# Clustered attention with two mixing layers: the counts test and the zeroing operations placed behind a slot's first row maximum

**Profiler page.** The page is one execution under the profiler, slowest core; times in us unless marked ns, Lnnn a source line. Parts: engine busy times, 40 slices in busy tenths (PEclk is TensorE's granted clock), DMA queues, the critical chain, the costliest instruction groups (busy, mean ns, idle before and its releaser), DMA issues.

```text
span 681.9 us, 10280 instructions
## 1 busy us (share of the span) xinstructions
PE 654.1 (96%) x3591; PEld 592.5 (87%) x3591; DVE 406.8 (60%) x738; ACT 331.1 (49%) x666; POOL 277.5 (41%) x201
## 2 busy tenths in 40 slices
PE   6789999999999999999999999999899999999998
PEld 2467787778777877889999999998799999999998
DVE  4855878788888788964853534415357378244040
ACT  4557777778686878772452614424121333033030
POOL 7767665666666567000000000599343594000000
PEclk9899999999999999999999999999899999999999
DMA  8352634527160604040000000440000020000000
GB/s 235 89 144 60 149 100 110 139 71 184 25 162 14 149 17 137 6 151 1 0 0 0 0 0 1 139 138 1 1 0 1 1 93 0 24 36 25 35 36 36
DMA packets 30475, 42.84 MB, mean 63 GB/s; under 512 B 15328, under 2 KB 18144, under 8 KB 30432
## 3 DMA queue, kind: packets, MB, share of 16 engines
q1 hardware_dynamic: 30432, 42.28, 22.1%
HBM read 22.61 MB, written 3.15 MB: 38 GB/s over the span
## 4 chain that ended last, share of the span: by engine, by line
PE 79%; DVE 7%; issue 4%; POOL 3%; POOLq 3%; ACT 2%; DMA 1%; DVEq 0%; SPq 0%; ACTq 0%
PE ps_v L1138 8%; PE ps_x L1247 7%; PE ps_x L1248 7%; PE ps_x L1249 7%; PE ps_s L1247 6%; PE ps_s L1249 6%; PE ps_s L1248 6%; PE ps_v L1249 5%; PE ps_v L1247 5%; PE ps_v L1248 5%; PE ps_s L1114 4%; PE ps_x L1090 4%; PE ps_s L1115 4%; DVE halfmax L1476 2%; PE ps_v L1131 2%
## 5 line engine op out<-in xcount | busy, mean ns | idle before, releaser
L1476 DVE TENSOR_REDUCE halfmax<-ps_x 128x1 f32<-128x384 f32 x186 | 101.2, 553 | 46.3 <-PE ps_x L1090 44.4
L642 POOL TENSOR_TENSOR plo<-whole,phi 128x768 fp32r<-128x768 f32 x42 | 76.6, 1824 | 56.0 <-ACT phi L801 54.5
L1090 PE MATMUL ps_x<-k,q 128*128 128x384 f32 (+1 forms) x186 | 89.0, 481 | 6.9 <-DVE halfmax L1476 3.7
L1138 PE MATMUL ps_v<-probs,vones 128*128 128x384 f32 x200 | 79.9, 486 | 0.1
L1114 PE MATMUL ps_s<-q,k 128*128 128x384 f32 x192 | 69.0, 359 | 0.6 <-ACT phi L801 0.6
L514 POOL TENSOR_SCALAR t1h<-stage 128x1536 fp32r<-128x1536 f32 x1 | 1.5, 1473 | 161.0 <-PE ps_x L1249 161.0
L1115 PE MATMUL ps_s<-q,k 97*128 97x384 f32 (+1 forms) x192 | 64.8, 338 | 0.0
L1090 PEld LDWEIGHTS ps_x<-k,q 128*128 128x128 f32 (+1 forms) x186 | 35.5, 191 | 24.9 <-DVE halfmax L1476 8.2
L800 ACT ACTIVATE whole<-ps_s 128x384 f32<-128x384 f32 x84 | 41.7, 496 | 28.3 <-PE ps_s L1115 27.4
L803 ACT ACTIVATE probs<-ps_s 128x384 f32<-128x384 f32 x100 | 43.9, 496 | 19.9 <-PE ps_s L1115 19.4
L1701 DVE TENSOR_TENSOR xt<-xt,ps_x 128x384 f32<-128x384 f32 x16 | 8.9, 554 | 68.4 <-PE ps_x L1249 68.4
(11 more groups left out here) (344 smaller groups left out, 1862.4 us busy)
## 6 DMA issues: line engine op xcount, KB each, us to landing
k<-kh SPq DMA_DIRECT2D x28, 192.0 KB, 3.3
q<-qh SPq DMA_DIRECT2D x28, 192.0 KB, 3.6
qraw<-in_q_t SPq DMA_DIRECT2D x8, 384.0 KB, 4.6
kraw<-in_k_t SPq DMA_DIRECT2D x8, 384.0 KB, 5.2
vones<-in_v SPq DMA_DIRECT2D x16, 192.0 KB, 4.2
stage<-in_w_ch SPq DMA_DIRECT2D x4, 768.0 KB, 5.4
out_t<-xt SPq DMA_DIRECT2D x16, 192.0 KB, 1.9
k<-kl SPq DMA_DIRECT2D x14, 192.0 KB, 3.9
```

The lines of the kernel that those rows point to most:

```text
L642: pool.tensor_tensor(plo[k % 2][:, :], whole[k % 2][:, :], f32(phi[k % 2][:, :]), ALU.subtract).then_inc(plo_done, 1)
L1090: pe.matmul(rough_bank(q, n), q1[i][h][r, t * P:(t + 1) * P], k1[i][h][r, half * HALF:(half + 1) * HALF], start=True, stop=True).then_inc( ...
L1138: mm = pe.matmul(dst, vones[i][h][:, c, :], whole_probs(n, cut)[:, cols], start=(c == 0), stop=(c == KC - 1))
L1476: dve.tensor_reduce(halfmax[:, n // 2, n % 2:n % 2 + 1], rough_bank(q, n), AX.X, ALU.max).then_inc(halfmax_ready, 1)
```

**Timings so far.**

| what | value |
|---|---|
| median of 3 runs | 682.72 us (682.36 to 683.5) |
| profiled execution, its own time | 683.75 us |
| its span in the trace | 681.9 us |
| TensorE matmuls busy | 654.1 us (96%) |
| VectorE busy | 406.8 us (60%) |
| ScalarE busy | 331.1 us (49%) |
| GpSimd busy | 277.5 us (41%) |

**Reference program.**

```python
q_assign = np.argmax(np.einsum('bhsd,hcd->bhsc', q_n, c_n), axis=-1)   # B, H, S, D = 2, 8, 768, 64
k_assign = np.argmax(np.einsum('bhsd,hcd->bhsc', k_n, c_n), axis=-1)   # 16 clusters
mask = q_assign[:, :, :, None] == k_assign[:, :, None, :]
scores = scale * np.matmul(q, k.transpose(0, 1, 3, 2))
scores = np.where(mask, scores, -1000000000.0)
scores = scores - np.max(scores, axis=-1, keepdims=True)
attn = np.exp(scores)
attn = attn / (np.sum(attn, axis=-1, keepdims=True) + 1e-09)
return np.matmul(attn, v).astype(np.float32)
```

**Patch.** The counts test moves on VectorE from the end of slot 5 to the place behind the first row maximum of slot 6. The two zeroing operations move from the ends of slots 7 and 8 to the places behind the first row maxima of slots 8 and 9. On TensorE the second spread product moves from the middle of slot 8, ahead of the value products, to the end of slot 8. Nothing is added or taken away. In `between(n, u)`, n is the slot and u the place in it; the lines stand in the order in which they are issued.

```diff
@@ TensorE, step()
                 if front and n == KC - 1:
                     masks(q + 1)
-                if front and n == 8:
-                    spread(q + 1, 1)
                 if isinstance(p, int) and p == 0 and n == 0:
                     between(3)
...
                     between(3 + half)
-                if front and n == 7:
-                    spread(q + 1, 0)
+                if front and n in (7, 8):
+                    spread(q + 1, n - 7)
@@ VectorE, step(), between(n, u)
-                if front and (n, u) == (5, 2):
+                if front and (n, u) == (KC, 0):
                     has_keys(r)
                 if front and (n, u) in ZERO_AT:
                     zero_lonely(r, i, ZERO_AT.index((n, u)))
...
         DIVIDE_AT = ((2, 0), (4, 1), (7, 0), (9, 0), (10, 0), (11, 2))
         CHOOSE_AT = (((1, 2), (2, 0), (3, 0), (3, 1), (3, 2)), (), ((3, 0), (3, 1), (3, 2), (4, 0), (4, 1)))
-        ZERO_AT = ((7, 2), (8, 2))
+        ZERO_AT = ((8, 0), (9, 0))
```

**Effect.** Run time went up by 0.58%.

The changed kernel took 689.5 us (median of 19 runs, 686.86 to 691.04); the kernel before, 684.69 us over 19 runs taken beside it and earlier (682.36 to 688.37). The ratio is 1.0058, with a 95% interval of 1.0042 to 1.0075: at 684.69 us that is +4.0 us (2.9 to 5.1). The medians lie 4.8 us apart; the ratio agrees with that of the means of the 19 runs. The kernel is slower, by an amount clear of the scatter but well under 2%.

The account below looks back on a forecast made before the run. The prediction took TensorE to bound the attention part. A cost of 3.7 us less a saving of 0.7 us gave +3.0 us; it forecast 685.8 us, range 684.2 to 687.2 us, with chance 0.87 of slower.

Parts of the forecast that it names:

- the base: Time of the kernel before, to which the predicted +3.0 us was added: 682.72 us, median of three runs.
- the saving: Second spread product at the end of slot 8: finds the first zeroing long done, saving about 0.7 us.
- The cost of the wait: Slot 10 transposes, steps 1 to 5: TensorE idles about 0.7 us each for the second zeroing, 3.7 us in all.
- None of it taken back later: After the slot 10 transposes: the +3.0 us stays whole, since the following waits start from TensorE's own products.
- The counts test: On VectorE: moves by about half a slot, into time in which VectorE idles; put at nothing.
- The clock as a rival: Rival in a follow-up: TensorE's lower clock makes the difference, at least +2.5 us remaining with zeroing first; no chance given.

**Why the prediction was right in its mechanism and wrong in its number.**

The prediction said that TensorE would wait for the second zeroing in slot 10 of steps 1 to 5, 3.7 us in all, that the moved spread product would save 0.7 us, and that 682.72 us would become 685.8 us (684.2 to 687.2); its own terms add up to 685.7. The time was 689.5 us, 1.0058 times that of the kernel before (1.0042 to 1.0075), or +4.0 us: the direction and the cause were right, the number lay outside the range. Of the 3.8 us between 685.7 and 689.5, 2.0 are the base, 0.7 the saving that didn't come, 0.5 a loss on the way into step 6 that the sum lacks, less 0.2 by which the waits were put too high; the other 0.8 is the difference between the medians (4.8 us) and the ratio (4.0 us).

- **The main cause, shown.** VectorE runs in order, and at the same place in slot 9 the code issues a piece of the division ahead of the second zeroing. Maximum and division hold VectorE for 1.76 us from the start of the maximum to the start of the zeroing (123.18 to 124.94 us), and TensorE's row-maximum transposes, which write into the bank that the zeroing reads, wait for its end. With the zeroing put ahead of the division and all else as changed, the kernel took 1.000 times the time before (0.998 to 1.002); with this one zeroing moved alone, 1.0070 times (1.0047 to 1.0092); with it one maximum later still, 1.0095 times, each wait 0.46 us longer. The place behind the maximum by itself costs nothing that the times show.
- **The cost of the wait: right.** Predicted were some 0.7 us for each step; the stretch from the first spread product to the transposes grew by 0.62 to 0.73 us in five steps, 3.5 us for 3.7. The row of the wait shows less, 0.59 us, because it counts idle time from the modelled end of the product before.
- **The saving: wrong, the term that was mis-sized.** The prediction took the 0.8 us that weight loads had waited for the first zeroing as time to be won, without asking whether the matmuls waited too. They didn't. In step 2 before the change (start, duration, instruction):

```profile
119.72 0.34 PE L1115 MATMUL ps_s<-q,k 128*128 128x384 f32 x1
119.89 0.10 PEld L1068 LDWEIGHTS ps_s<-onehot_t,has_w 128*128 128x128 bf16 x1 [0.16 <-DVE qraw L1471]
120.07 0.81 PE L1138 MATMUL ps_v<-probs,vones 128*128 128x384 f32 x2
```

The weight load waited 0.16 us while the product of 119.72 us ran; the spread product followed that at 119.90 us, before its modelled end (120.06), and the next came at 120.07: these products follow each other at 0.17 to 0.18 us, the one whose weight load waited like its neighbour. With the wait gone the distance from the first spread product to the last value product ahead of the transposes was 4.67 us for 4.70 us. With all of the change but the second zeroing's move the kernel took 1.0015 times the time before (0.9995 to 1.0035), and in its trace the stretch from the spread product to the transposes was 0.02 to 0.05 us shorter in each step, 0.2 us in five: no saving shows in the time.
- **"None of it taken back later" held; that nothing is added later didn't.** The stretch from the transposes of slot 10 in step 5 to those of slot 4 in step 6 is 0.5 us longer, though no moved instruction runs in it. GpSimd starts on `qh` when the second zeroing has ended, so its queue runs late, and one of its operations now holds a multiplication of the division on VectorE for longer, which delays a maximum that TensorE waits for (last section). With the second zeroing ahead of the division, or left in slot 8, this stretch took 14.38 us, as in the kernel before (14.35 us), and TensorE waited 0.43 us there; in the three kernels with it behind the division it took 14.84 to 14.88 us and the wait was 0.89 to 0.94 us.
- **The base: wrong.** The sum was added to the median of three runs, 682.72 us. Over 19 runs the kernel before took 684.69 us, between 682.36 and 688.37; single runs scatter by more than the whole effect. A range for the time as such had to hold that too. From the later base the predicted +3.0 us would have meant 687.7 us, still just above the range; the interval of the difference (2.9 to 5.1 us) just holds +3.0 us. That makes neither the saving nor the missing loss right.
- **The counts test: right.** It was put at nothing, and its move shows in no wait of the changed kernel's trace.
- **The clock as a rival: refuted.** The profile of the changed kernel had a mean granted clock of 0.987 against 0.995. But the kernel with only the order of division and zeroing put right ran at 0.982 in its profile and wasn't slower in its median, while the one with the second zeroing moved alone was slower at 0.993. The single runs settle it: over its 19 runs the changed kernel had a mean clock of 0.991, as had the kernel before over the 27 runs beside the experiments. At like clocks (0.990 to 0.993) the changed kernel took 686.9 to 690.2 us (14 runs) and the kernel before 682.8 to 686.1 us (15 runs); the kernel with the second zeroing moved alone, on the same chip as these 15, took 686.5 to 689.5 us (7 runs). Neither range overlaps with that of the kernel before.

**What to carry to other kernels.**

On an engine that runs in order, "behind operation X" means behind everything that is issued at that place: list what else stands there, and add it up to the operation that another engine waits for. Where only one of two operations at a place has a waiter on the bottleneck engine, it goes first; here that order alone was worth 4 us. A wait of TensorE's weight loads isn't time to be won unless the matmuls, too, stand apart at that place. And where single runs scatter by 6 us, as here, the median of three is no base for an effect of 3 or 4 us.

**What the runs showed of the hardware.**

**The division's multiplication on VectorE stands still while a GpSimd operation runs.** It has two inputs in SBUF, the on-chip memory, and takes 0.29 us when GpSimd is idle. On the way from step 5 into step 6, VectorE before the change (first fence) and after it (second), with the GpSimd operation that it met and the matmul that waited (rows by engine, not in order of time):

```profile
223.85 1.28 DVE L1494 TENSOR_TENSOR xt<-xt,sums 128x128 f32<-128x128 f32 x1
...
223.16 1.83 POOL L642 TENSOR_TENSOR plo<-whole,phi 128x768 fp32r<-128x768 f32 x1 [0.81 <-ACT phi L801]
...
225.65 0.44 PE L1090 MATMUL ps_x<-k,q 128*128 128x384 f32 x1 [0.42 <-DVE halfmax L1476]
```

```profile
227.80 1.79 DVE L1492 TENSOR_TENSOR xt<-xt,sums 128x128 f32<-128x128 f32 x1
...
227.64 1.81 POOL L642 TENSOR_TENSOR plo<-whole,phi 128x768 fp32r<-128x768 f32 x1 [0.39 <-issue]
...
230.11 0.44 PE L1090 MATMUL ps_x<-k,q 128*128 128x384 f32 x1 [0.94 <-DVE halfmax L1474]
```

Both multiplications end 0.14 us after the GpSimd operation, at 225.13 for 224.99 and at 229.59 for 229.45 us. So do the others of steps 1 to 6 that begin well inside a GpSimd operation with two inputs: they end 0.14 to 0.17 us after it. They are held until about its end (0.14 us is less than the 0.29 us that the multiplication takes alone, so the recorded end isn't the exact moment), and the profile counts the hold as busy time. Against the transposes of step 5 in slot 10, the multiplication begins at the same time in both (5.89 and 5.87 us later) and the GpSimd operation 0.5 us later (5.20 and 5.71). So it holds the multiplication 0.5 us longer, and TensorE's wait for the next maximum grows by the same 0.5 us (0.42 to 0.94). Over the whole trace the multiplications are busy 7.3 us longer (total and mean of one in ns, before and after):

```profile
L1494 DVE TENSOR_TENSOR xt<-xt,sums 128x128 f32 (+1 forms) x48 | 22.4, 467 | 4.4 <-DVE sums L1491 0.7
```

```profile
L1492 DVE TENSOR_TENSOR xt<-xt,sums 128x128 f32 (+1 forms) x48 | 29.7, 618 | 4.4 <-DVE sums L1489 0.7
```

In steps 1 to 4 that costs TensorE nothing: from the transposes of slot 10 to those of slot 4 of the next step it takes 15.6 us before and after. The Trainium skill ("SBUF — State Buffer", section "SBUF: two separate sides") says that a VectorE operation with two SBUF inputs and a GpSimd operation that reads SBUF lock a shared pair of ports for a whole instruction, and that the later one is blocked; these rows agree.

**The same idle stretch of TensorE is followed by the lower clock in one run and not in another.** Stretches of 4 us: busy time of PE, PEld, DVE, ACT and POOL with the number of instructions, granted clock, share and rate of the DMA. Before the change:

```profile
40.00:44.00 4.00, 1.29 (x7) 1.17 (x7) 1.31 (x3) 1.11 (x3) 3.49 (x3) 1.00 1.00 228
44.00:48.00 4.00, 3.62 (x20) 2.87 (x18) 3.33 (x8) 1.87 (x5) 1.56 (x2) 1.00 0.44 169
```

After it:

```profile
40.00:44.00 4.00, 1.76 (x7) 1.32 (x7) 1.30 (x5) 0.66 (x2) 3.49 (x3) 0.90 0.99 223
44.00:48.00 4.00, 3.96 (x15) 3.32 (x15) 2.21 (x5) 1.94 (x4) 1.10 (x2) 0.68 0.37 142
```

In both, TensorE is mostly idle from 40 to 44 us. Only in the second does the granted clock leave its upper level of 2.4 GHz for part of the time (a mean of 0.90, then of 0.68 from 44 to 48 us; at its lower level, 1.2 GHz, it would be 0.50). The transposes of step 0 in slot 10 come at 60.71 instead of 60.02 us although those of slot 4 of that step were half a microsecond earlier (44.10 for 44.58). Such stretches go with part of the distance of the two profiled spans. In the layers behind attention, where the program is the same, the changed kernel's profile loses 7.3 - 4.5 = 2.8 us more (the last transposes of attention come at 265.52 for 261.06 us), and there it has a stretch at a lower clock that the profile before lacks (0.75 and 0.82 from 304 to 312 us) and a longer one further on (0.86, 0.50 and 0.78 from 484 to 496 us, for 0.72 and 0.86 from 480 to 488 us). The scatter between runs goes with the clock too: of the 27 runs of the kernel before beside the experiments, the five with a mean granted clock of 0.995 to 0.997 took 682.2 to 682.7 us, the seven at 0.987 to 0.988 took 683.9 to 687.6 us. How much of the scatter the clock causes isn't shown.
